# One schedule over 160 tiles for attention and the dense products, with q and k turned on VectorE

### What is the reference?

```python
# q, k, v: (4, 8, 576, 64); tau = 0.02
scores = scale * np.matmul(q, k.transpose(0, 1, 3, 2))
thresh = np.max(scores, axis=-1, keepdims=True) - tau
scores = np.where(scores >= thresh, scores, -1000000000.0)
scores = scores - np.max(scores, axis=-1, keepdims=True)
attn = np.exp(scores)
attn = attn / (np.sum(attn, axis=-1, keepdims=True) + 1e-09)
x = np.matmul(attn, v)                 # then (tokens 2304, 512)
a = x @ w1; b = x @ w2                 # w1, w2: (512, 1024)
u = (a * b @ w3) @ w_out               # w3: (1024, 1024), w_out: (1024, 512)
h = u @ w_in                           # (512, 2048)
g = h * (1.0 / (1.0 + np.exp(-h)))
out = g @ w_out2                       # (2048, 512)
```

### What was edited?

One plan covers all 160 tiles, and the loop over batches is gone: every slot is written out. Dense jobs are cut into pieces (a k step of three matmuls), and a slot gets as many as fit a room of 3.5 us less what the scores, the transposes and the v product take by the plan's own constants; up to 0.85 us of pieces go ahead of the transposes. A job may stay open over several slots, and banks are given out when jobs begin. The v product is done in two halves in two slots, and x is split into high and low by halves. The dense jobs of a batch may begin five slots after its tiles (three before), and the plan runs to slot 167. Of a head, q and k are loaded in blocks of 32 by 32 and turned by one VectorE transpose of 128 by 576; ScalarE and GpSimd split the turned tensor into high and low with one operation each, and transfers within SBUF place q and swap k. The threshold becomes an addition of its own on VectorE, and the exponent's bias a small ScalarE operation ahead of the exponential. The chunks of the second block are as before.

```diff
+    STEPS = {"pv": 1, "w3t": 1, "w34": KF, "a": KX, "b": KX, "u": KF}
+    STEP_US = {"pv": 1.2, "w3t": 0.44, "w34": 0.354, "a": 0.4, "b": 0.4, "u": 0.4}
+    TURN_US, SCORE_US = 0.55, 0.53
+    ROOM_US = (3.5, 3.5, 3.5, 3.5)
+
...
+    def dense_stream():
+
+        for i in range(KF):
+            for e in range(2):
+                yield ("w3t", i, e), 3
+            for e in range(2):
+                yield ("w34", i, e), 3
+        for b in range(B - 1):
+            for job in dense_jobs(b):
+                yield job, SLOTS * (b + 1) + 5 + job[2]
+
+    def make_plan():
+
+        plan, done_at, spare = {}, {}, 0.0
+        stream = list(dense_stream())
+        step = 0
+        for s in range(FIRST, LAST + 1):
             h, t = divmod(s, NT)
+            early, late = [], []
+            spare = min(spare, 0.3) + ROOM_US[min(max(s, 0) // SLOTS, B - 1)]
+            spare -= TURN_US if 0 <= s - 2 < TILES else 0.0
+            spare -= SCORE_US if 0 <= s + 2 < TILES else 0.0
+            if t in (2, 3) and 1 <= h <= HEADS:
+                early.append((("pv", h - 1, t - 2), 0, 1))
+                done_at[("pv", h - 1, t - 2)] = s
+                spare -= STEP_US["pv"]
+            while stream:
+                job, since_slot = stream[0]
+                if job[0] == "w34" and job[2] == 0 and step == 0:
+                    since_slot = done_at[("w3t", job[1], 1)] + 1
+                if s < since_slot:
+                    break
+                n = min(STEPS[job[0]] - step, int(spare / STEP_US[job[0]] + 0.5))
+                if n <= 0:
+                    break
+                spare -= n * STEP_US[job[0]]
+                where = early if not late and sum((b - a) * STEP_US[j[0]] for j, a, b in early) + n * STEP_US[job[0]] <= 0.85 else late
+                where.append((job, step, step + n))
+                step += n
+                if step == STEPS[job[0]]:
+                    done_at[job] = s
+                    stream.pop(0)
+                    step = 0
+            plan[s] = (early, late)
+        assert not stream, stream
+        return plan, done_at
+
...
+    def give_banks():
+
+        pieces = [piece for s in plan for part in plan[s] for piece in part]
+        pieces += [(job, 0, STEPS[job[0]]) for job in TAIL]
+        given, used, order, open_jobs = {}, [0, 0], [0, 1], {}
+        for job, first, end in pieces:
+            if first == 0:
+                bank = next(n for n in order if n not in open_jobs.values())
+                used[bank] += 1
+                given[job] = (bank, used[bank])
+                open_jobs[job] = bank
+            if end == STEPS[job[0]]:
+                bank = open_jobs.pop(job)
+                order.remove(bank)
+                order.append(bank)
+        return given
+
+    turn_of = give_banks()
...
     def sp_load_qk(sp, g):
 
         for n, src in enumerate((q_rows, k_rows)):
-            head = one_head(src, g)
-            sp.dma_start(qk_raw[:, n, 0:FULL, D:2 * D],
-                         head[0:FULL * P].rearrange("(t p) d -> p t d", p=P)).then_inc(qk_landed[n], 16)
-            sp.dma_start(qk_raw[0:REM, n, FULL, D:2 * D], head[FULL * P:S]).then_inc(qk_landed[n], 16)
-
+            for i in range(2):
+                row = n * D + i * SQ
+                sp.dma_start(qk_blk[row:row + SQ, :].rearrange("p (j c) -> p j c", c=SQ),
+                             src[g, :, i * SQ:(i + 1) * SQ].rearrange("(j p) c -> p j c", p=SQ)).then_inc(qk_landed, 16)
+
...
+    def sp_place_q(sp, g):
+
+        odd = g % 2
+        sp.wait_ge(qk_hi_made, g + 1)
+        sp.dma_start(q_st[0:D, odd, 0:S].bitcast(F32), k_st[0:D, odd, 1, :].bitcast(F32)).then_inc(q_placed[odd], 16)
+        sp.wait_ge(qk_lo_made, g + 1)
+        sp.dma_start(q_st[D:P, odd, 0:S].bitcast(F32), k_st[0:D, odd, 0, :].bitcast(F32)).then_inc(q_placed[odd], 16)
+
+    def sp_swap_k(sp, g):
+
+        odd = g % 2
+        sp.wait_ge(q_placed[odd], 32 * (g // 2 + 1))
+        sp.dma_start(k_st[0:D, odd, 0, :].bitcast(F32), k_st[D:P, odd, 1, :].bitcast(F32)).then_inc(k_swapped[odd], 16)
         sp.dma_start(k_st[0:D, odd, 1, :].bitcast(F32), k_st[D:P, odd, 0, :].bitcast(F32)).then_inc(k_swapped[odd], 16)
...
+    def pe_piece(pe, job, first, end):
+
+        bank, n = turn_of[job]
         acc = acc_ps[:, bank, :]
+        if first == 0:
+            since(pe, bank_free[bank], n - 1)
+        kind = job[0]
+        if kind == "pv":
+            last = pe_pv(pe, job, acc)
+        elif kind == "w3t":
+            last = pe_w3t(pe, job, acc)
+        elif kind == "w34":
+            last = pe_w34(pe, job, acc, first, end)
+        elif kind == "u":
+            last = pe_u(pe, job, acc, first, end)
+        else:
+            last = pe_ab(pe, job, acc, first, end)
+        if end == STEPS[kind]:
+            last.then_inc(job_ready[bank], 1)
+
+    def pe_attention(pe):
+        for s, (early, late) in plan.items():
+            for job, first, end in early:
+                pe_piece(pe, job, first, end)
+            if tile_there(s - 2):
+                pe_transpose(pe, s - 2)
+            for job, first, end in late:
+                pe_piece(pe, job, first, end)
+            if tile_there(s + 2):
+                pe_scores(pe, s + 2)
+
...
+    def act_split_qk(act, g):
+
+        act.wait_ge(qk_turned, g + 1)
+        since(act, scores_ready, (g - 1) * NT)
+        nc.scalar.copy(k_st[:, g % 2, 1, :], qk_t[:, :]).then_inc(qk_hi_made, 1)
+
...
+    def act_exp(act, s):
+
+        m, one = rows(s), slice(s % 2, s % 2 + 1)
+        act.wait_ge(max_ready, s + 1)
+        nc.scalar.activation(exp_bias[0:m, one], row_max[0:m, one], ACT.Copy, scale=-SCALE).then_inc(bias_ready, 1)
+        act.wait_ge(bias_ready, s + 1)
+        since(act, transposed, s - 3)
+        nc.scalar.activation(halves(prob[0:m, s % 4, :]), sc_ps[0:m, s % 2, :, 0:HALF],
+                             ACT.Exp, bias=exp_bias[0:m, one], scale=SCALE).then_inc(exp_ready, 1)
...
+    def dve_turn_qk(dve, g):
+
+        dve.wait_ge(qk_landed, 64 * (g + 1))
+        since(dve, qk_lo_made, g)
+        nc.vector.transpose(qk_t[:, :], qk_blk[:, :]).then_inc(qk_turned, 1)
+
...
+    def dve_threshold(dve, s):
+
+        m, one = rows(s), slice(s % 2, s % 2 + 1)
+        dve.wait_ge(max_ready, s + 1)
+        nc.vector.tensor_scalar(thr[0:m, one], row_max[0:m, one], thr_add[0:m, :], None, ALU.add).then_inc(thr_ready, 1)
+
...
+    def pool_split_qk(pool, g):
+        pool.wait_ge(qk_hi_made, g + 1)
+        nc.gpsimd.tensor_tensor(k_st[:, g % 2, 0, :], qk_t[:, :], k_st[:, g % 2, 1, :].bitcast(F32),
+                                ALU.subtract).then_inc(qk_lo_made, 1)
+
```

More of the change, by code:

```diff
@@ L232, in build_kernel @@
[L232 to L262, removed]
+                jobs += [("a", b, half, m), ("b", b, half, m)]
@@ L263, in wait_job, with ended, wait_read, fixed @@
+    turn_of = give_banks()
+    def ended(s, part):
+        return [job for job, first, end in plan[s][part] if end == STEPS[job[0]]] if s in plan else []
+    def wait_job(eng, job):
+        bank, n = turn_of[job]
         eng.wait_ge(job_ready[bank], n)
-    def wait_read(eng, b, job):
-        bank, n = job_turn(b, job)
+    def wait_read(eng, job):
+        bank, n = turn_of[job]
         eng.wait_ge(bank_free[bank], n)
+    def fixed(c):
+        return isinstance(c, int)
+    def tile_there(s):
+        return 0 <= s < TILES
@@ new lines, in rows, with make_x_slots @@
+    def rows(s):
+        return REM if s % NT == FULL else P
+    def make_x_slots():
+        slots = {}
+        for b in range(B):
+            for pair in range(KX):
+                for e in range(2):
+                    at_slot = done_at[("pv", H * b + 2 * pair + 1, e)] + 1
+                    prior = ("b", b - 1, e, KF - 1) if b > 0 else ("w34", KF - 1, 1)
+                    at_slot = max(at_slot, done_at[prior] + 1)
+                    if b + 1 < B:
+                        assert at_slot < done_at[("pv", H * (b + 1) + 2 * pair, e)], (b, pair, e, at_slot)
+                    slots.setdefault(at_slot, []).append((b, pair, e))
+        return slots
@@ L278, in wait_aside @@
             eng.wait_ge(semaphore, count)
[L280 to L319, removed]
@@ new lines, in pe_pv @@
+    def pe_pv(pe, job, acc):
+        _, g, e = job
+        cols = slice(e * HALF, (e + 1) * HALF)
+        if e == 0:
+            pe.wait_ge(v_hi_made, g + 1)
+            pe.wait_ge(v_lo_made, g + 1)
+            pe.wait_ge(pt_hi_made, (g + 1) * NT)
+            pe.wait_ge(pt_lo_made, (g + 1) * NT)
+            pe.wait_ge(pt_rem_made, 2 * (g + 1))
+        for kt in range(FULL):
+            for part in (pt_hi, pt_lo):
+                nc.tensor.matmul(acc[:, 0:HALF], v_st[:, g % 2, kt, :], part[:, kt, cols],
+                                 start=(kt == 0 and part is pt_hi), stop=False)
+        return nc.tensor.matmul(acc[:, 0:HALF], v_st[:, g % 2, FULL, :], pt_hi[:, FULL, cols], start=False, stop=True)
```

(134 more changed lines are left out.)

846 lines of the change are left out of this document (310 added, 536 removed).

### What did one profiled run look like?

One profiled execution on the slowest core, in us unless ns is written; L12 is line 12 of the kernel. 1 busy time (PEld: TensorE's weight loads), 2 busy tenths in 40 slices (PEclk: granted clock), 3 DMA queues, 4 the chain that ended last, 5 costly groups with the idle time before them and its releaser, 6 DMA issues.

```text
span 1139.9 us, 23297 instructions
## 1 busy us (share of the span) xinstructions
PE 1072.0 (94%) x7680; PEld 1013.6 (89%) x7680; DVE 584.6 (51%) x1480; ACT 532.7 (47%) x1223; POOL 551.2 (48%) x869
## 2 busy tenths in 40 slices
PE   4888886999999999999999899999999999999998
PEld 3877775999998999999999899989899898998997
DVE  3767777787876868778778541162121121121220
ACT  4665656665656656666566451332142241231320
POOL 4555557665656656666556421382241341332421
PEclk9999998999999999999999999999999999999999
DMA  7312322112121212121211030501001001001000
GB/s 248 83 46 72 84 53 60 34 43 60 38 55 41 54 48 56 38 65 29 64 40 42 22 148 22 194 13 37 10 28 37 9 28 37 9 28 37 0 19 19
DMA packets 84323, 58.41 MB, mean 51 GB/s; under 512 B 63488, under 2 KB 72192, under 8 KB 83712
## 3 DMA queue, kind: packets, MB, share of 16 engines
q1 hardware_dynamic: 84224, 57.17, 18.0%
HBM read 38.27 MB, written 9.44 MB: 42 GB/s over the span
## 4 chain that ended last, share of the span: by engine, by line
PE 52%; POOL 1%; issue 1%; DVE 1%; ACT 1%; DMA 0%; POOLq 0%; SPq 0%
PE sc_ps L593 16%; PE tr_ps L610 9%; PE trem_ps L610 9%; PE acc_ps L532 8%; PE acc_ps L544 4%; PE sc_ps L469 2%; PE acc_ps L517 2%; PE tr_ps L485 1%; PE acc_ps L499 1%; POOL g_lo L1026 0%; DMA wi_raw<-in_moe_w_in_dram 0%; PE trem_ps L487 0%; POOL wo_hi L1024 0%; POOL x_lo L996 0%; DVE pt_lo L859 0%
## 5 line engine op out<-in xcount | busy, mean ns | idle before, releaser
L1026 POOL TENSOR_TENSOR g_lo<-gate,g_hi 128x256 fp32r<-128x256 f32 x144 | 108.0, 752 | 244.7 <-ACT g_hi L798 244.6
L963 POOL TENSOR_SCALAR prob<-prob,row_inv,p_add 128x576 f32<-128x576 f32 (+1 forms) x160 | 132.4, 827 | 155.9 <-DVE row_inv L853 155.2
L789 ACT ACTIVATE sig<-sc_ps 128x256 f32<-128x256 f32 x144 | 55.3, 384 | 256.7 <-PE sc_ps L593 256.7
L532 PE MATMUL acc_ps<-x_hi,w_hi 128*128 128x288 f32 x512 | 156.4, 305 | 7.4 <-POOL x_lo L996 4.4
L593 PE MATMUL sc_ps<-u_hi,wi_hi 128*128 128x256 f32 x576 | 162.0, 281 | 1.3 <-DVE gate L934 1.3
L593 PE MATMUL sc_ps<-u_lo,wi_hi 128*128 128x256 f32 x576 | 161.6, 281 | 0.0
L593 PE MATMUL sc_ps<-u_hi,wi_lo 128*128 128x256 f32 x576 | 161.3, 280 | 0.0
L532 PE MATMUL acc_ps<-x_hi,w_lo 128*128 128x288 f32 x512 | 150.8, 295 | 0.0
L532 PE MATMUL acc_ps<-x_lo,w_hi 128*128 128x288 f32 x512 | 150.8, 294 | 0.0
L838 DVE SCALAR_TENSOR_TENSOR prob<-sc_ps,thr_bias,prob 128x576 f32<-128x576 f32 (+1 forms) x160 | 129.5, 810 | 22.3 <-ACT prob L637 16.8
L934 DVE TENSOR_TENSOR gate<-sc_ps,sig 128x256 f32<-128x256 f32 x144 | 61.0, 424 | 142.5 <-ACT sig L789 142.4
(11 more groups left out here) (105 smaller groups left out, 2700.7 us busy)
## 6 DMA issues: line engine op xcount, KB each, us to landing
k_st<-k_st SPq DMA_DIRECT2D x64, 144.0 KB, 2.5
u_dram<-u_sb SPq DMA_DIRECT2D x32, 144.0 KB, 1.8
u_raw<-u_dram SPq DMA_DIRECT2D x9, 512.0 KB, 3.9
out_dram<-o_sb SPq DMA_DIRECT2D x18, 256.0 KB, 2.0
qk_nat<-in_q_dram SPq DMA_DIRECT2D x32, 128.0 KB, 2.2
qk_nat<-in_k_dram SPq DMA_DIRECT2D x32, 128.0 KB, 2.4
v_raw<-in_v_dram SPq DMA_DIRECT2D x32, 128.0 KB, 2.2
w_row<-in_moe_w_dram SPq DMA_DIRECT2D x8, 512.0 KB, 3.6
```

The lines of the kernel that those rows point to most:

```text
L532: last = nc.tensor.matmul(acc[:, 0:HALF], w[:, kt, m * P:(m + 1) * P], x[:, kt, cols], start=(kt == 0 and w is hi and x is x_hi), stop=(kt ...
L963: nc.gpsimd.tensor_scalar(p, p, row_inv[0:m, s % 2:s % 2 + 1], p_add[0:m, :], ALU.mult, ALU.add).then_inc(normed, 1)
L1026: nc.gpsimd.tensor_tensor(g_lo[:, m, :], gate[:, m % 2, :], g_hi[:, m, :].bitcast(F32), ALU.subtract).then_inc(g_lo_made, 1)
```

### How fast was the old version?

| | us |
|---|---|
| median time of three runs | 1143.34 |
| span of the profiled execution | 1139.9 |
| TensorE matmul busy | 1072.0 (94%) |
| VectorE busy | 584.6 (51%) |
| GpSimd busy | 551.2 (48%) |
| ScalarE busy | 532.7 (47%) |
| DMA, mean rate | 51 GB/s |

### What did the forecast say?

It took TensorE to set the pace from 205 us to the end of the attention slots, with VectorE the first batch's floor; 1143 - 38 - 18 + 3 = 1090 us, 8 times in 10 between 1070 and 1120.

### Faster or slower?

New time over old: 1.0047, so close to no change.

The changed kernel takes 1149.09 us (median of six runs, 1146.79 to 1149.84) beside 1142.63 us for the kernel before; the ratio is 1.0047, 95% interval 1.0031 to 1.0063. So it is half a per cent slower, where 1090 us was forecast.

A forecast was written before the change was run, and what follows sets the result against it.

The forecast's parts named there:

- 38 us saved for the transposes of q and k on TensorE: Taking the turning of q and k off TensorE saves about 38 us over 32 heads.
- 18 us more for an evener first batch: From 20 to 205 us, 185 us become about 157; 10 are transposes already counted, so 18 more.
- 3 us of new waits: Charge for a bank open longer, the ScalarE bias before each exponential, and q and k arriving in small blocks: 3 us.
- all of the transposes' time lies where TensorE sets the end: All of the 38 us counts where TensorE sets the end, except some 10 us in the first batch.
- the runs of four transposes: 256 transposes in 64 runs of four on TensorE, 0.65 us a run, of which 0.48 was counted as engine time.
- the pairs: Part of q and k turning on TensorE, counted with the 64 runs of four to make about 38 us.
- The first batch was to give 28 us: From 20 to 205 us, 185 us were expected to become about 157, 10 of it from transposes and 18 more.
- the floor of the first batch: VectorE limits the first batch: 0.75 us more per head, less threshold time, so 133 us fall to about 127.
- The way to the other side: In 160 slots TensorE waits for mask or transposed tile, losing 0.6 us each (96 us): about 1186 us; slower overall 0.04.

The follow-up runs named there:

- the fastest version: Changed kernel with the v product's first half read early on ScalarE and VectorE, and VectorE taking leftover jobs before the mask: 1098.44 us (0.960).

### Why was the prediction wrong?

The prediction summed 38 us saved for the transposes of q and k on TensorE, 18 us more for an evener first batch, and 3 us of new waits, and came to 1090 us; the kernel took 1149.1 us.

The step that failed most is the 3 us for new waits. It named the bank that stays open longer and priced it at next to nothing, and it didn't see that the change also moves a read of the other bank. In the changed kernel TensorE waits 38.3 us for one event, VectorE's sum of the v product into x, which frees a bank; the kernel before has no such wait. Two parts of the change make this together. A dense job in pieces keeps one of the two banks over a slot's end, so that the v product and all that follows share the other. And ScalarE and VectorE read the first half of the v product only after the transposed tile, the exponential and the tile's low part, where the kernel before read it ahead of the transposed tile (a bank free 3.0 us after the product, 0.95 us before, in one slot of each). **This late reading is the main cause of the outcome.** With the v product's first half read ahead of them, and nothing else changed, the kernel took 1112.5 us, 37 us less. With VectorE also reading leftover jobs ahead of the mask it took 1098.4 us. With jobs dealt whole instead, and the late reading kept, it took 1132.0 us and the waits on x fell to 9.8 us.

The second step that failed is that all of the transposes' time lies where TensorE sets the end. TensorE was busy for 98% of the time there, and still the change of the turning alone, on the kernel before with its loop written out, took 1139.3 us beside 1139.0 without it. TensorE's busy time from 200 to 600 us fell by 18 us (393.1 to 374.6), and its waits on the low part of a transposed tile rose from 4.8 to 20.6 us. A high mean share hid that the slots are uneven: the two slots of a head that held the q and k jobs have one a or b job besides, and VectorE is close behind TensorE there. That these are the slots that wait was not counted slot by slot. How the work is dealt does matter: with early reads and pieces the kernel took 1098.4 us, with early reads and whole jobs 1120.8 us. No run kept the transposes and took only the dealing and the early reads; but from the first a matmul to the chunks TensorE was without a matmul for 15.0 of 534.0 us in the kernel before, and that stage became 33.8 us shorter in the fastest version, so at least 19 us of it need the work that was taken away. The direction of this part of the change was right, but its parts were added up as if each were worth its own time.

The size of that term was off too. The busy time of matmuls fell from 1072.0 to 1042.6 us with the turning alone, and to 1041.0 us in the fastest version: 29 to 31 us, not 38. No run tells apart whether the runs of four transposes (0.48 us each in the sum) or the pairs were counted too high.

The first batch was to give 28 us (18, and 10 of the transposes). The first a matmul came at 199.7 us after 200.4 us, with two more tiles done by then. The scores began 2.0 us later (14.0 us instead of 12.0), and with the early reads the first a matmul came at 192.1 us. Spreading the jobs of the first batch over more slots, so that they ended at 171 us instead of 156, changed nothing (1148.6 us), so TensorE's load isn't what sets the pace of those slots. The slots behind those jobs show the same: from 156 to 200 us, 13 tiles with hardly any dense work, the changed kernel has (TensorE's matmuls, its weight loads, VectorE, ScalarE and GpSimd busy, with instruction counts; granted clock, DMA share, GB/s)

```profile
156.00:200.00 44.00, 30.69 (x166) 26.04 (x165) 34.59 (x97) 29.22 (x67) 32.37 (x55) 0.78 0.35 80
```

That is 3.4 us a slot, nearly the 3.5 us that the plan gives a full one, with no engine full; VectorE, the fullest, is busy for 34.6 of the 44 us. The prediction also made VectorE's load the floor of the first batch, to fall from 133 to 127 us up to 205 us; it was 140.3 us, with two more tiles in it. But that load isn't the pace either. With the new threshold alone VectorE was busy for 124.5 us from 20 to 205 us instead of 134.6, and the first a matmul came no earlier (200.8 us, 198.2 without it), while reading the v product early left VectorE's work as it was and brought it from 199.7 to 191.9 us. So what counts in those slots is the order in which the engines hand work on. Which link of the chain sets the 3.4 us was not found.

The threshold did become cheaper, 209 ns for a mean of 518, but alone that made the kernel before no faster (1146.8 us beside 1139.0); with the turning it took 4 us off (1135.3 beside 1139.3).

That the version with both early reads comes near the forecast (1098.4 beside 1090) does not bear out the terms of the sum. Ahead of the first a matmul it gained 8.3 us, where 28 was forecast, with two more tiles in it; from there to the chunks it gained 33.8 us with two fewer, where 28 was forecast.

What held: the chunks didn't change (405.5 us in both), the transpose on VectorE costs 0.768 us where 0.75 was estimated, and writing the slots out costs nothing. The way to the other side that the prediction named, waits on the mask and the transposed tile in each slot, isn't what happened: those two were 12.1 and 7.8 us in the changed kernel, and 7.8 and 22.9 us already in the kernel before.

### What carries over to other kernels?

When a shared accumulator bank is held longer, ask for each of its readers where the read stands in that engine's program, and what the instructions ahead of it wait for: here the waits on the late bank came to 38.3 / 32 = 1.2 us a head, more than the matmul time of the ten removed transposes (31 / 32 = 1.0 us). An engine that is 98% busy on average need not turn removed work into time: look at the slots with least work, and at who is next to be waited for there. Parts of a change that pay only or more together (here less work, even dealing and early reading) can't be summed one by one from a profile.

### What did the runs show of the hardware?

The threshold of the kernel before had a mean of 518 ns (128 rows, 205 to 650 us), but over the whole span the median of its 160 is 220 ns and the longest 1956 ns. The timeline of the kernel before shows why (start, duration, engine):

```profile
301.18 0.87 POOL L948 TENSOR_TENSOR qk_nat<-qk_nat 128x320 fp32r<-128x320 f32 x1
301.31 0.75 DVE L831 SCALAR_TENSOR_TENSOR thr_bias<-tb_mul,row_max,tb_add 128x2 f32<-128x2 f32 x1
...
305.45 0.88 POOL L948 TENSOR_TENSOR qk_nat<-qk_nat 128x320 fp32r<-128x320 f32 x1
305.59 0.76 DVE L831 SCALAR_TENSOR_TENSOR thr_bias<-tb_mul,row_max,tb_add 128x2 f32<-128x2 f32 x1
...
308.69 0.22 DVE L831 SCALAR_TENSOR_TENSOR thr_bias<-tb_mul,row_max,tb_add 128x2 f32<-128x2 f32 x1
```

Both long ones end within 0.02 us of the GpSimd subtraction that began before them; the one with GpSimd idle takes 0.22 us. The longest of all, from 190.13 to 192.09 us, ran beside two GpSimd operations with no gap between them and ended 0.04 us after the second. The new threshold, which reads one tensor and one number a row, never took over 0.215 us, beside GpSimd too:

```profile
179.97 1.27 POOL L948 TENSOR_TENSOR w_lo<-w_raw,w_hi 128x512 fp32r<-128x512 f32 x1 [0.19 <-ACT w_hi L722]
...
180.51 0.20 DVE L786 TENSOR_SCALAR thr<-row_max,thr_add 128x1 f32<-128x1 f32 x1
```

The Trainium skill ("SBUF — State Buffer", section "Terms", its entry on the shared port pair) says that VectorE and GpSimd take turns at one pair of ports, which is held for a full instruction, and that the loser is blocked. The rows of the old threshold agree.

TensorE's clock fell in the slots without dense work of the changed kernel. The granted clock was still 1.00 from 156 to 165 us, while matmuls were busy for only 4.84 of the 9 us, then 0.66 from 165 to 175 us and 0.74 from 175 to 200 us, means that lie between the two levels of 1.2 and 2.4 GHz. The kernel before dips there too: 0.88 from 156 to 200 us. One of the 40 slices of its page stands at eight tenths and the other 39 at nine or more, so it was not at nine tenths or more in all. Matmuls of 288 columns then start about 0.24 us apart, here in the kernel with the v product read early:

```profile
181.03 0.44 PE L502 MATMUL acc_ps<-pt_hi,v_st 128*128 128x288 f32 x1
181.27 0.44 PE L502 MATMUL acc_ps<-pt_lo,v_st 128*128 128x288 f32 x1
181.51 0.44 PE L502 MATMUL acc_ps<-pt_hi,v_st 128*128 128x288 f32 x1
```

and 0.13 us apart at full clock (366.18, 366.31, 366.44 us in the changed kernel). The Trainium skill ("TensorE: Matmul & The Clock Gate", section "Wait — 56ns, not 53.3ns?") gives N columns over 1.2 GHz in the slow state, which is the 0.24 us seen, and N over 2.4 GHz plus 2.5 ns in the fast one, which would be 0.123 us; the rows show 0.13.
